# The order of the experts and the start of their stage, in a one-core attention and mixture-of-experts kernel

## The chip, the cores and the metric

One core of one Trainium2 chip runs the whole kernel. The metric is the device time of one execution in microseconds (us).

## The reference

Three blocks follow each other. The inputs are float32.

```python
# attention, 8 batches, 8 heads, 576 tokens, head size 64, 32 packs
p_packed = softmax(p @ k.T / 8) @ v          # 32 packs attend to the tokens
out = softmax(q @ p_packed.T / 8) @ p_packed # tokens attend to the packs
x = out as [4608 tokens, 512]
# mixture of experts: 8 experts, one expert per token
e = argmax(x @ w_gate); gate = softmax(x @ w_gate)[e]
out = gate * (relu(x @ w1[e]) @ w2[e])       # w1: 512 x 1024, w2: 1024 x 512
# dense block
h = relu(x @ w_in); result = (s * h * h + b) @ w_out   # 512 x 2048 x 512
```

With the reference's inputs the gate sends whole batches to one expert: batch 0 with all its 576 tokens goes to expert 3, and the eight experts get 0, 576, 576, 576, 597, 490, 576 and 1217 tokens (worked out from the reference itself, not from the trace). Expert 0 is empty.

## The kernel before

**Attention.** The work goes in 16 units (`UNITS`), each half of a batch's heads (4 of 8). Step `it` of a software pipeline handles the scores of unit `it`, the second half of unit `it - 1` and the output of unit `it - 2`; TensorE (`iteration`, line 626), ScalarE (line 863), VectorE (the loop of `max_keys` to `out_x`) and GpSimd (lines 421 to 451) each run their own list of these steps, tied by semaphores. In step `it` TensorE first makes the scores of unit `it`, then turns the k of unit `it + 1` (`turn_k`, line 510), makes the scores of the packs, turns the rest of k and q (`turn_kq`), mixes (`mix_packs`, `mix_values`) and turns the rest of q. VectorE ends the softmax of the packs with `shift_packs`, which adds one to `shift_done`; after step `it` that semaphore is `it`. In every second step VectorE also finds each token's expert (`experts`) and its rank within that expert (`positions`), with sums that TensorE makes in `ranks`; GpSimd then scatters the token rows to `x_by_expert` in DRAM, six indirect DMAs for a batch (`scatter`, line 411).

**Loads.** All loads of the attention stage go through SyncE, which works its list strictly in order: for each unit `u` `load_k(u)`, `load_q(u)`, in some units one chunk of expert weights, and `load_v(u)` (lines 328 to 334). k, q and v have two buffers each. `load_v(u)` waits until TensorE has mixed the values of unit `u - 2`. A `chunk` (line 293) is 512 KB of weights and goes to one of two `weights_raw` buffers:

```python
def chunk(c_, n, src):
    need(sp, conv, n - 1)
    sp.dma_start(raw_view(c_, src), src).then_inc(raw_in[c_ % 2], 16)
```

so chunk `n` waits until `conv` is `n - 1`, that is until chunk `n - 2` has been split in two parts. In the attention stage ScalarE makes the high part (`round_high`) and GpSimd the low part (`round_low`, line 385), which adds one to `conv` and itself waits for `shift_done`. Before the change chunk `n` (0 to 6) is loaded at unit `2n + 2` and `round_low(n)` waits for `shift_done` of `2n + 2`.

**Experts.** After the last ranks VectorE works out tables (lines 1169 to 1205): how many slots of 128 tokens each expert has, where each slot's rows start, which weights it needs. Every expert gets at least one slot (line 1177, the maximum with 1), in the order 0 to 7. Then TensorE runs the slots: `slot_in`, `slot_up`, `slot_turn` and `slot_down`, 24 matmuls for up and 24 for down and 12 transposes, in a loop over slots (line 726). Two halves of `weights_split` hold the weights of two experts; GpSimd splits the next expert's 8 chunks (`split`) once the slots that used that half are done (`release`, line 461), and after the last experts those of `w_in` and `w_out`. The dense block follows.

## Time and profile before

| | us |
|---|---|
| median of 3 runs (1557.11 to 1561.43) | 1557.53 |
| the profiled execution, its own time | 1553.64 |
| span of the profile, first to last instruction | 1551.9 |
| TensorE busy in the span | 1458.8 (94%) |
| VectorE, ScalarE, GpSimd busy | 474.2, 480.3, 415.6 |

In the chain of work that ended last TensorE has 90% of the span. Cut by time the page falls in three: the attention stage up to some 206 us, where TensorE is busy six to eight tenths; the 40 slots of the experts, up to some 709 us; and the dense block, where TensorE is busy without a break. All of the change lies in the first, and at the border to the second.

### The profile page before, as it was taken

The numbers are of one execution on the slowest core, as the hardware profiler recorded it, in microseconds if no ns is written. First come the engines' busy times: TensorE is split into PE (matmuls) and PEld (weight loads), VectorE is DVE, ScalarE is ACT, GpSimd is POOL, SyncE is SP. The second block draws the span as 40 slices with busy tenths as digits, with TensorE's granted clock in tenths as the row PEclk, the third lists the DMA queues.
The fourth block names the chain that finished last, engine by engine and source line by source line (L and its number), as shares of the span: only waits on it lengthen the run. The fifth ranks groups of instructions, "written<-read, shape, count | busy, mean of one in ns | idle before, by whom it ended". The sixth has DMA issues, their size and how long they took to land.

```text
span 1551.9 us, 24717 instructions
## 1 busy us (share of the span) xinstructions
PE 1458.8 (94%) x8664; PEld 1174.5 (76%) x8665; DVE 474.2 (31%) x808; ACT 480.3 (31%) x973; POOL 415.6 (27%) x278
## 2 busy tenths in 40 slices
PE   6887369999999999998999999999999999999996
PEld 5655258888888888886888888888888888888885
DVE  3777621111111111113523232322323232332322
ACT  5666123333333333332222222222222222222221
POOL 0244678448266557104501010100101010010100
PEclk9899679999999999999999999999999999999998
DMA  9688345234243343212101010100101000000000
GB/s 309 220 264 250 120 147 159 87 108 133 70 141 108 109 122 115 81 48 90 61 14 42 7 41 14 38 10 14 41 8 41 14 34 14 14 27 0 27 1 27
DMA packets 52860, 122.93 MB, mean 79 GB/s; under 512 B 6609, under 2 KB 12753, under 8 KB 52817
## 3 DMA queue, kind: packets, MB, share of 16 engines
q1 hardware_dynamic: 33728, 79.21, 16.8%
q10 hardware_dynamic: 13136, 24.19, 5.1%
q0 software_dynamic: 5952, 18.92, 3.4%
q8 instruction: 31, 0.51, 0.1%
q14 instruction: 13, 0.10, 0.0%
HBM read 90.78 MB, written 31.52 MB: 79 GB/s over the span
## 4 chain that ended last, share of the span: by engine, by line
PE 90%; DVE 3%; issue 3%; DMA 1%; POOL 1%; ACT 1%; another core or an unknown queue 0%; SPq 0%; ACTq 0%; DVEq 0%; POOLq 0%
PE psum L674 18%; PE psum L676 18%; PE psum L675 18%; PE psum L750 8%; PE psum L748 8%; PE psum L749 8%; PE psum L718 2%; PE psum L507 1%; PE psum L683 1%; PE psum L736 1%; PE psum L568 1%; PE psum L547 1%; POOL x_by_expert L418 1%; PE psum L609 1%; PE psum L622 1%
## 5 line engine op out<-in xcount | busy, mean ns | idle before, releaser
L1241 DVE SCALAR_TENSOR_TENSOR s_r_r<-r_relu,s_col 128x512 f32<-128x512 f32 x144 | 116.1, 806 | 450.4 <-ACT r_relu L972 450.4
L482 POOL DMA_INDIRECT out_dram<-out_sb,out_row_of_y x36 | 36.0, 1001 | 747.2 <-ACT out_sb L982 739.0
L674 PE MATMUL psum<-weights_split,gT_hi 128*128 128x512 f32 x576 | 230.8, 401 | 2.3 <-DVE gT_lo L1243 2.2
L972 ACT ACTIVATE r_relu<-psum 128x512 f32<-128x512 f32 x144 | 86.1, 598 | 471.7 <-PE psum L750 456.9
L675 PE MATMUL psum<-weights_split,gT_hi 128*128 128x512 f32 x576 | 227.7, 395 | 0.0
L676 PE MATMUL psum<-weights_split,gT_lo 128*128 128x512 f32 x576 | 227.6, 395 | 0.0
L750 PE MATMUL psum<-yT_hi,weights_split 128*128 128x512 f32 x576 | 227.2, 394 | 0.0
L748 PE MATMUL psum<-yT_hi,weights_split 128*128 128x512 f32 x576 | 226.1, 393 | 0.1
L749 PE MATMUL psum<-yT_lo,weights_split 128*128 128x512 f32 x576 | 225.8, 392 | 0.0
L396 POOL TENSOR_TENSOR weights_split<-weights_raw,one 128x1024 fp32r<-128x1024 f32 x70 | 135.5, 1936 | 253.9 <-PE psum L676 242.7
L398 POOL TENSOR_TENSOR weights_split<-weights_raw,weights_split 128x1024 fp32r<-128x1024 f32 x70 | 170.0, 2428 | 5.5
L1243 DVE SCALAR_TENSOR_TENSOR gT_lo<-s_r_r,b_col,gT_hi 128x512 fp32r<-128x512 f32 x144 | 114.4, 794 | 114.1 <-ACT gT_hi L975 113.3
L975 ACT ACTIVATE gT_hi<-s_r_r,b_col 128x512 fp32r<-128x512 f32 x144 | 104.3, 724 | 126.9 <-DVE s_r_r L1241 121.1
L674 PE MATMUL psum<-weights_split,hT_hi 128*128 x320 | 130.6, 408 | 4.7 <-issue 4.7
L674 PE MATMUL psum<-weights_split,xT_hi 128*128 x320 | 130.9, 409 | 2.8 <-DVE xT_lo L1217 2.8
L1223 DVE TENSOR_TENSOR hT_lo<-psum,hT_hi 128x512 fp32r<-128x512 f32 x80 | 51.5, 686 | 265.9 <-ACT hT_hi L908 265.9
L674 PEld LDWEIGHTS psum<-weights_split,gT_hi 128*128 128x128 f32 x576 | 108.3, 188 | 28.0 <-issue 2.4
L676 PEld LDWEIGHTS psum<-weights_split,gT_lo 128*128 128x128 f32 x576 | 108.2, 188 | 26.2
L749 PEld LDWEIGHTS psum<-yT_lo,weights_split 128*128 128x128 f32 x576 | 108.4, 188 | 25.8
L676 PE MATMUL psum<-weights_split,xT_lo 128*128 x320 | 127.6, 399 | 0.0
L675 PE MATMUL psum<-weights_split,xT_hi 128*128 x320 | 127.4, 398 | 0.0
L675 PE MATMUL psum<-weights_split,hT_hi 128*128 x320 | 127.2, 398 | 0.0
(151 smaller groups left out, 1832.4 us busy)
## 6 DMA issues: line engine op xcount, KB each, us to landing
weights_raw<-in_moe_w_dram SPq DMA_DIRECT2D x64, 512.0 KB
x_slot<-x_by_expert ACTq DMA_DIRECT2D x40, 257.0 KB, 2.8
y_sorted<-y_slot ACTq DMA_DIRECT2D x40, 256.5 KB, 3.3
k_sb<-in_k_dram SPq DMA_DIRECT2D x16, 576.0 KB, 6.5
q_sb<-in_q_dram SPq DMA_DIRECT2D x16, 576.0 KB, 7.7
v_sb<-in_v_dram SPq DMA_DIRECT2D x48, 192.0 KB
y_tile<-y_sorted SPq DMA_DIRECT2D x32, 256.5 KB, 2.7
weights_raw<-in_moe_w_in_dram SPq DMA_DIRECT2D x8, 512.0 KB
```

The lines of the kernel that those rows point to most:

```text
L396: nc.gpsimd.tensor_tensor(hi, raw[c_ % 2][:], one[:].to_broadcast([P, CH]), ALU.mult).then_inc(hi_done, 1)
L398: nc.gpsimd.tensor_tensor(lo, raw[c_ % 2][:], hi, ALU.subtract).then_inc(conv, 1)
L674: nc.tensor.matmul(dst, lhs[0][:, col:col + P], rhs[0], start=first_, stop=False)
L675: nc.tensor.matmul(dst, lhs[0][:, col:col + P], rhs[1], start=False, stop=False)
L676: return nc.tensor.matmul(dst, lhs[1][:, col:col + P], rhs[0], start=False, stop=last_)
L748: nc.tensor.matmul(ps[:, HFB + f % 2, :], w[0], yT[0][:, k_, :], start=(k_ == 0), stop=False)
L749: nc.tensor.matmul(ps[:, HFB + f % 2, :], w[0], yT[1][:, k_, :], start=False, stop=False)
L750: last = nc.tensor.matmul(ps[:, HFB + f % 2, :], w[1], yT[0][:, k_, :], start=False, stop=(k_ == KD - 1))
L972: nc.scalar.activation(rel[:], ps[:, HFB + par, :], ACT.Relu).then_inc(rel_done, 1)
L975: nc.scalar.activation(gT[par][0][:], sq[par][:], ACT.Identity, bias=b_col[:]).then_inc(ghi_done, 1)
L1241: nc.vector.scalar_tensor_tensor(sq[par][:], rel[:], s_col[:], rel[:], ALU.mult, ALU.mult).then_inc(sq_done, 1)
L1243: nc.vector.scalar_tensor_tensor(gT[par][1][:], sq[par][:], b_col[:], gT[par][0][:], ALU.add, ALU.subtract).then_inc(glo_done, 1)
```

## The change

It does four things.

1. The weights loaded in the attention stage are those of the expert that has most tokens in batch 0 (`lead_expert`, on VectorE in step 5). SyncE reads that expert's number at unit 8. Its eight chunks are loaded at units 8 to 15, one at each unit, ahead of `load_v`; they are rounded by ScalarE in steps 9 to 16 and by GpSimd after `shift_done` has reached `9 + n`. No chunks are loaded at units 2 to 7.
2. Slot 0 holds the first 128 rows of that expert. SyncE loads them as soon as the scatters that can hold them have landed (`lead_count` works out in step 16 whether batches 0 to 5 are enough), ahead of the last ranks and the tables. The scatters of batches 6 and 7 are issued after the last ranks. `slot_up(0)` waits for no table.
3. The tables order the experts: the lead first, then by number, empty ones last and without a slot. There are two sets, `tables` (rows) and then `wtables` (weights). The loads of empty experts at the end repeat the last expert, whose slots they share.
4. The logits of the last batch are summed on VectorE rather than GpSimd; chunks 8 and 9 (the second expert's first two) are split by GpSimd like the others, no longer by ScalarE and VectorE.

```diff
--- before.py
+++ after.py
...
@@ -328,22 +366,34 @@
             for u in range(2, UNITS):
                 load_k(u)
                 load_q(u)
-                if u % 2 == 0:
-                    n = u // 2 - 1
-                    chunk(n, n, expert_chunk(0, n))
+                if u == UNITS - NCH:
+                    sp.wait_ge(lead_done, 2)
+                    lead_ = sp.value_load(lead_i[0:1, 0:1], min_val=0, max_val=E - 1)
+                    row = sp.value_load(lead_row[0:1, 0:1], min_val=0, max_val=(E - 1) * REG)
+                if u >= UNITS - NCH:
+                    n = u - (UNITS - NCH)
+                    chunk(n, n, expert_chunk(lead_, n))
                 load_v(u)
...
-                chunk(n % NCH, n, expert_chunk(n // NCH, n % NCH))
+
+            sp.wait_ge(need_done, 1)
+            sent = sp.value_load(sent_need[0:1, 0:1], min_val=BATCH_DMA, max_val=2 * BATCH_DMA)
+            for b in range(XBUFS):
+                sp.wait_ge(x_sent[b], 2 * BATCH_DMA if b < 2 else sent)
+            sp.wait_ge(t0_full, UNITS)
+            sp.wait_ge(t1_full, UNITS)
+            sp.dma_start(xin[:], rows_dram[bass.ds(row, P), :]).then_inc(xin_in, 16)
+            sp.wait_ge(wtables, 1)
+            second = sp.value_load(expert_of[0:1, 1:2], min_val=0, max_val=E - 1)
+            for n in range(EARLY, 2 * NCH):
+                chunk(n % NCH, n, expert_chunk(second, n % NCH))
             sp.dma_start(s_col[:], s_in.unsqueeze(0).to_broadcast([P, 1])).then_inc(sb_in, 16)
             sp.dma_start(b_col[:], b_in.unsqueeze(0).to_broadcast([P, 1])).then_inc(sb_in, 16)
 
 
             with sp.Fori(2, E) as e:
+                loaded = sp.value_load(expert_of[0:1, bass.ds(e, 1)], min_val=0, max_val=E - 1)
                 for c_ in range(NCH):
-                    chunk(c_, e * NCH + c_, expert_chunk(e, c_))
+                    chunk(c_, e * NCH + c_, expert_chunk(loaded, c_))
...
             def round_low(n):
 
                 pool.wait_ge(hi_done, n + 1)
-                pool.wait_ge(shift_done, 2 * n + 2)
+                pool.wait_ge(shift_done, min(UNITS - NCH + 1 + n, UNITS))
                 nc.gpsimd.tensor_tensor(part(0, 1, n * CH, CH), raw[n % 2][:], part(0, 0, n * CH, CH), ALU.subtract).then_inc(conv, 1)
...
-            round_low(0)
             pool.wait_ge(id_steps, 3)
             sum_logits(0)
-            round_low(1)
...
-                if b + 1 == B:
-                    for j in range(4):
-                        scatter(b - 1, j)
-                sum_logits(b)
+                if 3 <= b < B - 1:
+                    round_low(2 * b - 6)
+                if b + 1 < B:
+                    sum_logits(b)
...
-                    round_low(b + 1)
+                    if b >= 3:
+                        round_low(2 * b - 5)
                     scatter(b - 1, 2)
                     pool.wait_ge(xlg_done, u + 1)
                     scatter(b - 1, 3)
-            for j in range(4, J):
+            pool.wait_ge(pos_done, B)
+            for j in range(J):
                 scatter(B - 2, j)
             for j in range(J):
                 scatter(B - 1, j)
...
-            pool.wait_ge(conv, EARLY + 2)
-            for n in range(EARLY + 2, 2 * NCH):
+            for n in range(EARLY, 2 * NCH):
                 split(n % NCH, n, WBUF)
-            pool.wait_ge(tables, 1)
+            pool.wait_ge(wtables, 1)
...
             ranks(B - 1)
             pe.wait_ge(xa_done, UNITS)
-            pe.wait_ge(rank_read, B + 1)
-            pe.wait_ge(tables, 1)
...
-            before3 = pe.value_load(slots_m3[0:1, 0:1], min_val=N // P - 3, max_val=SLOTS - 3)
             slot_in(0)
             slot_up(0)
+            pe.wait_ge(rank_read, B + 1)
+            slot_turn(0)
             slot_in(1)
-            slot_turn(0)
-            with pe.Fori(1, before3 + 2) as s:
+            slot_down(0)
+            pe.wait_ge(wtables, 1)
+            before3 = pe.value_load(slots_m3[0:1, 0:1], min_val=N // P - 3, max_val=SLOTS - 3)
+            slot_up(1)
+            slot_in(2)
+            slot_turn(1)
+            with pe.Fori(2, before3 + 2) as s:
                 slot_up(s)
                 slot_in(s + 1)
                 slot_down(s - 1)
...
-                if it >= 2 and it % 2 == 0:
-                    round_high(it // 2 - 1)
+                if it > UNITS - NCH:
+                    round_high(it - (UNITS - NCH) - 1)
...
+            x_hi(0)
+            keep_columns(0, 0)
+            act.wait_ge(need_done, 1)
+            sent = act.value_load(sent_need[0:1, 0:1], min_val=BATCH_DMA, max_val=2 * BATCH_DMA)
+            for b in range(XBUFS):
+                act.wait_ge(x_sent[b], 2 * BATCH_DMA if b < 2 else sent)
             act.wait_ge(tables, 1)
             before3 = act.value_load(slots_m3[0:1, 0:1], min_val=N // P - 3, max_val=SLOTS - 3)
-
-            for sent in x_sent:
-                act.wait_ge(sent, BATCH_DMA * B // XBUFS)
-            load(0)
-            round_high(EARLY)
-            round_high(EARLY + 1)
-            x_hi(0)
-            keep_columns(0, 0)
             load(1)
             relu(0)
+            h_hi(0)
             x_hi(1)
             keep_columns(1, 1)
+            for sent in x_sent:
+                act.wait_ge(sent, 2 * BATCH_DMA)
             load(2)
-            h_hi(0)
...
+            def sum_last_logits():
+                b = B - 1
+                heads = lgx[:, b % 2]
+                dve.wait_ge(xlg_done, UNITS)
+                dve.wait_ge(lg_done, b)
...
+            def lead_expert():
+
+                dve.wait_ge(rank_read, 2)
+                nc.vector.reduce_max(lead_max[:], base[0:1, :], AX.X).then_inc(lead_steps, 1)
+                dve.wait_ge(lead_steps, 1)
+                nc.vector.tensor_scalar(lead_eq[:], base[0:1, :], lead_max[:, 0:1], None, ALU.is_equal).then_inc(lead_steps, 1)
+                dve.wait_ge(lead_steps, 2)
+                nc.vector.tensor_tensor(lead_eq[:], lead_eq[:], em8[0:1, :], ALU.mult).then_inc(lead_steps, 1)
+                dve.wait_ge(lead_steps, 3)
+                nc.vector.tensor_reduce(lead[:], lead_eq[:], AX.X, ALU.min).then_inc(lead_steps, 1)
+                dve.wait_ge(lead_steps, 4)
+                nc.vector.tensor_scalar_add(lead_i[:], lead[:], float(E)).then_inc(lead_done, 1)
+                nc.vector.tensor_scalar(lead_row[:], lead[:], float(E), float(REG), ALU.add, ALU.mult).then_inc(lead_done, 1)
+                nc.vector.tensor_scalar(lead_hot[:], em8[0:1, :], lead[:, 0:1], None, ALU.is_equal).then_inc(lead_steps, 1)
...
+            def lead_count():
+
+                dve.wait_ge(rank_read, B - 1)
+                dve.wait_ge(lead_steps, 5)
+                nc.vector.tensor_tensor(lead_part[:], base[0:1, :], lead_hot[:], ALU.mult).then_inc(lead_steps, 1)
+                dve.wait_ge(lead_steps, 6)
+                nc.vector.reduce_sum(lead_sum[:], lead_part[:], AX.X).then_inc(lead_steps, 1)
+                dve.wait_ge(lead_steps, 7)
+                nc.vector.tensor_scalar(few_first[:], lead_sum[:], float(2 * P), float(BATCH_DMA), ALU.is_lt, ALU.mult).then_inc(few_done, 1)
+                dve.wait_ge(few_done, 1)
+                nc.vector.tensor_scalar_add(sent_need[:], few_first[:], float(BATCH_DMA)).then_inc(need_done, 1)
 
...
                     out_logits(it - 2)
+                    if it == UNITS + 1:
+                        sum_last_logits()
                     out_x(it - 2, 2, xb_done)
+                if it == 5:
+                    lead_expert()
+                if it == UNITS:
+                    lead_count()
             positions(B - 1)
...
+            nc.vector.tensor_copy(values[:, 0, :], base[0:1, :])
+            nc.vector.tensor_copy(values[:, 1, :], eoff[0:1, :])
+            nc.vector.tensor_copy(values[:, 2, :], iota_f[0:1, 0:E])
+            step(nc.vector.tensor_scalar(key[:], base[0:1, :], 0.0, 16.0, ALU.is_equal, ALU.mult))
+            step(nc.vector.tensor_tensor(key[:], key[:], em8[0:1, :], ALU.add))
+            step(nc.vector.scalar_tensor_tensor(key[:], lead_hot[:], -64.0, key[:], ALU.mult, ALU.add))
+            step(nc.vector.tensor_tensor(less[:], key[:].unsqueeze(1).to_broadcast([1, E, E]),
+                                         key[:].unsqueeze(2).to_broadcast([1, E, E]), ALU.is_lt))
+            step(nc.vector.reduce_sum(place[:], less[:], AX.X))
+            step(nc.vector.tensor_tensor(at_place[:], place[:].unsqueeze(1).to_broadcast([1, E, E]),
+                                         iota_f[0:1, 0:E].unsqueeze(2).to_broadcast([1, E, E]), ALU.is_equal))
+            step(nc.vector.tensor_tensor(picked[:], at_place[:].unsqueeze(1).to_broadcast([1, 3, E, E]),
+                                         values[:].unsqueeze(2).to_broadcast([1, 3, E, E]), ALU.mult))
+            step(nc.vector.reduce_sum(ordered[:], picked[:], AX.X))
+            total, region_of, index_of = ordered[:, 0, :], ordered[:, 1, :], ordered[:, 2, :]
...
+            nc.vector.tensor_scalar(has[:], first_slot[:, 0:E], slots, None, ALU.is_lt)
+            step(nc.vector.tensor_scalar(none[:], first_slot[:, 0:E], slots, None, ALU.is_ge))
+            step(nc.vector.tensor_tensor(last_at[:], first_slot[:, 0:E], has[:], ALU.mult))
...
+            nc.vector.tensor_scalar(w_off[:], e_i[:], float(WBUF), None, ALU.mult).then_inc(wtables, 1)
 
             dve.wait_ge(tables, 1)
             before3 = dve.value_load(slots_m3[0:1, 0:1], min_val=N // P - 3, max_val=SLOTS - 3)
-            x_lo(0)
+            h_lo(0)
             x_lo(1)
-            h_lo(0)
             with dve.Fori(1, before3 + 2) as s:
                 x_lo(s + 1)
```

## Rows read from the trace of the kernel before

**Rows 1.** Page head, then busy time by stretch (columns in its first line), attention's end.
```profile
span 1551.9 us, 24717 instructions
core 0: us, PE busy (x) PEld busy (x) DVE busy (x) ACT busy (x) POOL busy (x), PEclk, DMA share, GB/s
150.00:250.00 100.00, 62.69 (x616) 49.91 (x617) 42.57 (x122) 26.51 (x60) 70.24 (x54) 0.76 0.46 143
```

**Rows 2.** Timeline of SyncE's queue, steps 10 and 11: start, length, line, transfer.
```profile
107.41 1.28 SPq L318 DMA_DIRECT2D v_sb<-in_v_dram  x3
108.78 0.38 SPq L306 DMA_DIRECT2D k_sb<-in_k_dram  x1
109.69 0.42 SPq L297 DMA_DIRECT2D weights_raw<-in_moe_w_dram  x1
115.20 1.41 SPq L318 DMA_DIRECT2D v_sb<-in_v_dram  x3
```

**Rows 3.** Timelines of GpSimd and SyncE, where a chunk does wait for rounding.
```profile
154.72 2.35 POOL L389 TENSOR_TENSOR weights_split<-weights_raw,weights_split 128x1024 fp32r<-128x1024 f32 x1 [4.48 <-DVE a L1102]
157.10 0.35 SPq L297 DMA_DIRECT2D weights_raw<-in_moe_w_dram  x1
```

**Rows 4.** Timeline of step 10 (even): TensorE turns k, VectorE, GpSimd rounds.
```profile
109.89 0.87 PE L507 MATMUL psum<-ident,k_sb 128*128 128x128 f32 x6
111.78 0.78 DVE L1094 STREAM_TRANSPOSE a<-psum 128x576 f32<-128x576 f32 x1 [0.27 <-PE psum L568]
115.64 2.36 POOL L389 TENSOR_TENSOR weights_split<-weights_raw,weights_split 128x1024 fp32r<-128x1024 f32 x1 [4.48 <-DVE a L1102]
```

**Rows 5.** Timelines of VectorE and GpSimd, odd steps 9 (first row) and 11.
```profile
105.81 0.92 POOL L418 DMA_INDIRECT x_by_expert<-x_rows,row_of_token_sb  x1 [3.83 <-DVE a L1102]
122.55 0.78 DVE L1094 STREAM_TRANSPOSE a<-psum 128x576 f32<-128x576 f32 x1 [1.65 <-remote]
125.28 0.92 POOL L418 DMA_INDIRECT x_by_expert<-x_rows,row_of_token_sb  x1 [3.76 <-DVE a L1102]
```

**Rows 6.** View of the tile k_sb: issue to landing of its 16 loads.
```profile
DMA to landing us min/median/max: 4.8/6.5/9.4
```

**Rows 7.** Timeline of TensorE, step 14: k of the last unit.
```profile
148.86 0.87 PE L507 MATMUL psum<-ident,k_sb 128*128 128x128 f32 x6
```

**Rows 8.** Work at the lower granted clock: a k turn, and attention's last stretch by windows.
```profile
99.28 1.51 PE L507 MATMUL psum<-ident,k_sb 128*128 128x128 f32 x6
166.00:180.00 14.00, 7.39 (x130) 5.75 (x130) 8.65 (x25) 2.39 (x6) 8.63 (x11) 0.50 0.38 115
```

**Rows 9.** Timelines from the last scatter of batch 5 to slot 0.
```profile
179.07 0.92 POOL L418 DMA_INDIRECT x_by_expert<-x_rows,row_of_token_sb  x1 [0.31 <-issue]
183.57 0.18 DVE L1114 TENSOR_SCALAR l2e<-psum 96x24 f32<-96x24 f32 x1 [6.56 <-remote]
188.37 0.62 PE L589 MATMUL psum<-expert_onehot,ones 96*96 96x48 bf16 x6
189.63 0.14 DVE L1174 TENSOR_SCALAR cnt_i<-counts_so_far 1x8 int32<-1x8 f32 x1
195.95 0.18 DVE L1205 TENSOR_TENSOR slot_y_row<-x_f,x 1x43 int32<-1x43 f32 x1
200.74 0.38 ACTq L894 DMA_DIRECT2D x_slot<-x_by_expert  x1
203.55 1.11 PE L683 MATMUL psum<-ident,x_slot 128*128 128x128 f32 x4 [14.55 <-DMA x_slot<-x_by_expert]
206.26 0.79 PE L674 MATMUL psum<-weights_split,xT_hi 128*128 x1 [1.59 <-DVE xT_lo L1217]
```

**Rows 10.** Timelines of the slots: two turns, and GpSimd released after an expert's last slot.
```profile
229.01 1.04 PE L718 MATMUL psum<-ident,h_relu 128*128 128x128 f32 x8
241.52 1.04 PE L718 MATMUL psum<-ident,h_relu 128*128 128x128 f32 x8
291.94 1.90 POOL L396 TENSOR_TENSOR weights_split<-weights_raw,one 128x1024 fp32r<-128x1024 f32 x1 [23.81 <-PE psum L676]
```

More of the change, by code:

```diff
@@ L103, in build @@
         eoff = sb("expert_region", [SP_, E])
+        lead_max = sb("lead_count", [1, 1])
+        lead_eq = sb("lead_is_max", [1, E])
+        lead = sb("lead_minus_8", [1, 1])
+        lead_hot = sb("lead_onehot", [1, E])
+        lead_i = sb("lead_expert", [1, 1], I32)
+        lead_row = sb("lead_region", [1, 1], I32)
+        lead_part = sb("lead_counts", [1, E])
+        lead_sum = sb("lead_count_of_6", [1, 1])
+        few_first = sb("lead_is_short", [1, 1])
+        sent_need = sb("sent_before_slot_1", [1, 1], I32)
         lower = sb("strictly_lower", [SP_, SP_], BF16)
@@ L236, in build @@
         tables = sem("tables")
+        few_done, need_done = sem("few_done"), sem("need_done")
+        lead_steps, lead_done, wtables = sem("lead_steps"), sem("lead_done"), sem("wtables")
         xin_in = sem("xin_in")
@@ L1213, in _ @@
-            round_low(EARLY)
-            round_low(EARLY + 1)
             def x_lo(s):
@@ L1223, in h_lo, with step @@
                     nc.vector.tensor_tensor(hT[1][:, cols], ps[:, THB + n, :], hT[0][:, cols], ALU.subtract).then_inc(hlo_done, 1)
+            x_lo(0)
+            done = [0]
+            def step(ins, mark=None):
+                done[0] += 1
+                ins.then_inc(rt, 1)
+                dve.wait_ge(rt, done[0])
+                if mark is not None:
+                    assert mark == done[0], (mark, done[0])
+            for n_ in nslot:
+                nc.vector.memset(n_[:, :, 0:E], 0.0)
```

151 lines of the change are left out of this document (98 added, 53 removed).

## The prediction

> **What bounds the kernel now.** I read the page first, then busy time by stretch, then the timelines of the attention stage. The profiled execution took 1553.6 us, its span is 1551.9 us, the median of the runs is 1557.5 us, 3.9 us above it. From 206 us on TensorE hardly stops: a slot follows a slot every 12.5 us, 229.01 to 241.52 [rows 10]. Before that it idles: in the 100 us from 150 us on it is busy 62.7 us at a mean granted clock of 0.76 [rows 1], and between its last ranks, ended at 188.99, and its first transpose of slot 0 at 203.55 it does nothing [rows 9]. So there is time to win at the border, and a slot to win from the empty expert. But the attention stage itself runs on loads that are issued just one step ahead, and the change touches their queue.
>
> **The loads of steps 10 to 14: the term that decides.** SyncE works its list in order. In the kernel before, v of unit 11 is issued at 107.41, k of unit 12 behind it at 108.78, then a chunk at 109.69, and v of unit 12 at 115.20 [rows 2]. The chunk waits for nothing there, because it asks for the low part of the chunk two before it, which is two pairs of steps old. Where it does have to wait, it goes the moment GpSimd ends: rounding ends at 154.72 + 2.35 = 157.07, the chunk is issued at 157.10 [rows 3].
>
> After the change chunk n stands in the list at unit 8 + n, ahead of that unit's v and the next unit's k and q. It waits for round_low(n - 2), and that waits for shift_done of 9 + (n - 2) = 7 + n, which VectorE gives near the end of step 7 + n. But k of unit 9 + n, behind it in the list, is needed early in step 8 + n. So for n = 2 to 6 the k that step 8 + n turns is not issued before step 7 + n is over and GpSimd has rounded. Until now it was issued a whole step earlier. The two buffers of k are of no use any more: each step from 10 to 14 pays the full way round.
>
> The way round, per step:
> - From the release R to the landing of k, called L. The chunk's issue takes some 0.47 and the three of v 1.37 (107.41 to 108.78), so k is issued at R + 1.85 [rows 2]. A k lands 6.5 after its issue at the median, 4.8 at the least, 9.4 at the most [rows 6]; that makes 8.35, 6.65 and 11.25. These k had v ahead of them, not a chunk as well; its 512 KB at the 300 GB/s or so that the chip moves here would add 1.7, less the 0.47 counted, and 9.6 comes out. The queue is idle before R, which speaks for less. I take L = 8.9, with 7 and 10.5 as ends.
> - From the landing to the next release. In an even step the k turn starts at 109.89 and the rounding at 115.64, which takes 2.36: 5.75 + 2.36 + 0.1 = 8.2 [rows 4]. In an odd step VectorE's transpose comes 1.9 behind the k turn (109.89 to 111.78 [rows 4]); the scatter starts 2.73 behind that (122.55 to 125.28 [rows 5]), takes 0.92, and the new place of round_low is behind it: 0.1 + 1.9 + 2.73 + 0.92 + 0.16 + 2.36 = 8.2 too.
>
> So 17.1 us a step. The first release: the scatter of step 9 starts at 105.81 [rows 5], + 0.92 + 0.16 + 2.36 = 109.25. The fifth k lands at 109.25 + 5 x 8.9 + 4 x 8.2 = 186.55 and is turned 0.1 later; before, the turn of step 14 was at 148.86 [rows 7]. The stage is **37.8 later** (28.3 with L = 7, 45.8 with 10.5). Chunk 7 delays only v of unit 15, which step 15 wants last: no cost beyond this.
>
> TensorE's clock: at the lower level (1.2 GHz) the k turn took 1.51 against 0.87 [rows 8, 4], and in 166 to 180, where TensorE was busy 7.4 of 14 us, the granted clock was 0.50 [rows 8]. The new steps are busy some 7 of 17 us. The k turn and the scores behind it lie on the way round, and both slow down in that ratio: 1.1 a step, 5.5 for five. I take **+3** (0 to 6).
>
> The Trainium skill has rules for both terms. Its page "DMA: Bandwidth & Descriptors", Specifications and Anatomy of one DMA, gives some 2 us fixed and 358 GB/s from HBM for a core; chunk, v and k are 1.7 MB, so L would be an estimated 6.7 and the whole change some 11 us cheaper than I say. The trace speaks against it: v and k alone, 1.18 MB, took 7.9 from v's issue (1.37 + 6.5), where that rule gives 5.3. The Trainium skill's page "TensorE: Matmul & The Clock Gate", HAM oscillation, says that a matmul loop which waits for DMA between bursts restarts slow each time; by it the clock's term is 5.5, not 3. The row of 166 to 180 agrees.
>
> **The early steps.** Three chunks less at units 2 to 6 and lead_expert's seven small operations in step 5 (0.15 to 0.2 each, some 1.3): a gain of 0 to 3 against a loss of 0 to 1.3. I count 0. lead_count adds four dependent operations to VectorE in step 16, where the last mix waits for VectorE: **+0.9**. The last logits on VectorE cost some 0.5 on its chain and take 1.4 off GpSimd.
>
> **The border.** Before, slot 0 waits for all scatters and the tables, its load goes at 200.74, the transposes at 203.55, slot_up(0) at 206.26 [rows 9]. After, the rows of slot 0 are in DRAM once batch 5's last scatter (179.07 before) has landed, some 183; loaded by 186; so slot_in(0) waits only for the last ranks. These end at 188.37 + 0.62 = 189.0, or some 4 earlier if the 6.56 us for which VectorE stood before 183.57 with its input there go away [rows 9]; nothing in the profile names what held it. I take 188.1. slot_up(0) is 2.7 behind (203.55 to 206.26): 190.8, 15.5 earlier. Not all is kept. VectorE starts the tables only then: 6.5 as before (189.63 to 196.13), and 8 dependent steps of 0.22 more, less one reduction: to 198.9. Row load of slot 1: 0.6 and 2.8: 202.3. VectorE goes on with the second set, some 18 steps and two long ones: 5.5, to 204.4, before it does h_lo(0) and x_lo(1) (some 2.5): 206.9. So slot_down(0) runs 206.3 to 212, slot_up(1) and what follows 7.2 to 219.2. The same point (third slot_up) was behind the turn of 229.01, at 229.8 [rows 10]. **-10.6** (-7 to -15). The scatters of batches 6 and 7, now behind the last ranks, end some 7 us later than before; slot 2's load waits for them until some 208 and is wanted at 218, so they are covered.
>
> **The slot.** The empty expert's slot goes: one period, 12.51 [rows 10]. **-12.5**. The second expert's chunks are split from some 208 on, eight of 4.3 us, and are first wanted with slot 5 at 257: covered by the lead's five slots. Later experts keep 5 slots (62.6 us) for 35 us of splitting; GpSimd waited 23.81 us before 291.94 for a slot to end [rows 10], so a repeated load for the empty place is covered too.
>
> **The sum.** 37.8 + 3 + 0.9 - 10.6 - 12.5 = +18.6. On the profiled 1553.6 that is 1572.2; with the 3.9 to the median, **1576.1**; I say 1576.
>
> **The rivals.** (a) *The way round is shorter than I price it.* L near 6.7, the least landing there is [rows 6], and no slow clock: 26.6 + 0.9 - 23.1 = +4.4, 1562; speaks for it that the queue is empty at R. (b) *The loads stay hidden*, faster: if k were still ahead by a step the change is worth 0.9 - 10.6 - 12.5 = -22.2, 1535. It needs that the order of the list does not hold SyncE, against rows 3; it decides as soon as the five steps cost less than 22 us together, L below 5.8, which is under the least way of 6.65. (c) *More comes on top*: the odd steps keep the 1.65 us for which VectorE stood before 122.55 [rows 5], the longer code of VectorE stands at more places, L is 10.5: 1590 and more. (d) *The slot does not go*, because the empty expert is served after all: +12.5, 1588; rows 10 and the reference's counts speak against it.
>
> **How the numbers follow.** My case, +8 to +32: 0.68. (a), 1553 to 1565: 0.13, more than half of it within 0.3%. (b) 0.10. (c) and (d) 0.09. The range 1557 to 1590 leaves out (b), a part of (a), and the top of (c). 0.3% is 4.7 us, about what a measurement tells from no change: faster 0.11, same 0.08, slower 0.81.
>
> **What would show it.** In the profile after: SyncE's chunk 2 issued some 0.03 after a round_low's end, not behind q of unit 10; k turns of TensorE in steps 10 to 14 that wait for DMA, 17 us apart; attention's output ending some 40 us later; slot_up(0) some 3 us after the last ranks' end, not 17; 39 slots, not 40; all slots 12.5 us. Wrong I am if the k turns of steps 10 to 14 keep the 19.5 us a pair of before.

## The result, and the profile after

The changed kernel takes 1591.81 us (median, 1587.11 to 1594.89) against 1557.32 beside it: a ratio of 1.0218 (1.0195 to 1.0241), 34 us slower. The forecast was 1576, range 1557 to 1590, so the direction held and the size did not: 34.5 by the medians where 18.6 was forecast, and by the two profiled executions 36.7 (1590.36 against 1553.64). The working below uses the latter. In the experiments a ratio compares a kernel with runs of the kernel before that were made beside it, so two changed kernels are compared by their ratios.

First SyncE's queue in the steps where the chunks now stand. This is its timeline (start, length, line, transfer), with GpSimd's rounding from its own, answering to [rows 2, 3]:

```profile
112.45 2.37 POOL L439 TENSOR_TENSOR weights_split<-weights_raw,weights_split 128x1024 fp32r<-128x1024 f32 x1
114.99 0.34 SPq L335 DMA_DIRECT2D weights_raw<-in_moe_w_dram  x1
115.38 1.37 SPq L356 DMA_DIRECT2D v_sb<-in_v_dram  x3
116.86 0.37 SPq L344 DMA_DIRECT2D k_sb<-in_k_dram  x1
...
130.45 2.37 POOL L439 TENSOR_TENSOR weights_split<-weights_raw,weights_split 128x1024 fp32r<-128x1024 f32 x1 [11.70 <-ACT weights_split L902]
132.99 0.34 SPq L335 DMA_DIRECT2D weights_raw<-in_moe_w_dram  x1
```

The chunk goes 0.17 us after the rounding has ended, v behind it, k behind v: the chunk's wait holds k back. What TensorE and SyncE waited for says the same. First TensorE's view of waits from 100 to 250 us (us in total, times, longest), then that of SyncE's queue from 95 to 215 us:

```profile
PE psum L556 <- DMA k_sb<-in_k_dram: 41.1, 5, 9.2
```
```profile
SPq L335 <- POOL weights_split L439: 97.3, 6, 20.8
```

In the kernel before TensorE had no wait for k in that view at all. SyncE there waited once for rounding from 95 to 160 us, 8.9 us, and that was for the chunk at 157.10 [rows 3], behind the last k, q and v. The chain of waits that ends last runs through all five loads (start, length, what it waited for):

```profile
116.86 6.26 DMA k_sb<-in_k_dram
...
134.91 8.07 DMA k_sb<-in_k_dram
...
153.86 6.53 DMA k_sb<-in_k_dram
...
172.11 8.13 DMA k_sb<-in_k_dram
...
191.11 5.96 DMA k_sb<-in_k_dram
```

The chunks go at 114.99, 132.99, 151.90, 170.13, 189.16: a mean of 18.5 us apart. The turn of the fifth k, which was at 148.86 [rows 7], is here:

```profile
197.21 1.09 PE L556 MATMUL psum<-ident,k_sb 128*128 128x128 f32 x4 [7.25 <-DMA k_sb<-in_k_dram]
```

Then the way from the last ranks to the slots, against [rows 9, 10]: TensorE's and VectorE's timelines.

```profile
236.70 0.62 PE L638 MATMUL psum<-expert_onehot,ones 96*96 96x48 bf16 x6
237.18 1.09 PE L730 MATMUL psum<-ident,x_slot 128*128 128x128 f32 x4
239.77 0.77 PE L721 MATMUL psum<-weights_split,xT_hi 128*128 128x512 f32 x1 [1.49 <-DVE xT_lo L1263]
...
255.59 0.17 DVE L1365 TENSOR_SCALAR weight_offset<-e_i 1x43 int32<-1x43 int32 x1 [0.53 <-DVE e_i L1364]
256.52 1.29 DVE L1269 TENSOR_TENSOR hT_lo<-psum,hT_hi 128x512 fp32r<-128x512 f32 x2 [0.76 <-issue]
...
257.91 0.77 PE L721 MATMUL psum<-weights_split,hT_hi 128*128 128x512 f32 x1 [3.74 <-issue]
...
273.86 0.49 PE L721 MATMUL psum<-weights_split,xT_hi 128*128 x1 [1.24 <-DVE xT_lo L1263]
```

slot_up(0) starts 2.4 us after the last ranks' end at 237.32, as forecast. Before slot_down(0) TensorE stands idle for 3.74 us. Its row names no releaser ("issue"), but h_lo(0), which stands behind VectorE's second tables, ends at 257.81, 0.10 us ahead of it; the run with h_lo early tests this. Busy time by stretch (columns in the first line) shows the price of the attention stage against [rows 1]:

```profile
core 0: us, PE busy (x) PEld busy (x) DVE busy (x) ACT busy (x) POOL busy (x), PEclk, DMA share, GB/s
100.00:150.00 50.00, 29.88 (x582) 21.52 (x578) 25.39 (x67) 20.05 (x39) 14.86 (x16) 0.76 0.41 131
150.00:200.00 50.00, 24.16 (x396) 16.50 (x394) 17.69 (x43) 16.52 (x33) 16.68 (x19) 0.73 0.55 173
```

No engine is busy for more than 30 of 50 us, and the DMA engines are less than 0.6 busy: this is waiting in a closed round (release, load, turn of k, rounding, next release), not a resource at its limit.

The last part is the dense block, whose code the change leaves alone. The view of the output tensor gives the 36 writes (shortest/median/longest ns, then the first and the last start); before, then after:

```profile
L482 POOL DMA_INDIRECT out_dram<-out_sb,out_row_of_y x36: 957/962/1458, 816.7 to 1541.9; - x36
```
```profile
L531 POOL DMA_INDIRECT out_dram<-out_sb,out_row_of_y x36: 954/960/1476, 847.8 to 1578.6; - x36
```

725.2 us from the first to the last, now 730.8.

Where the 36.7 us lie, from landmarks in both traces:

| stretch | forecast | measured | how |
|---|---|---|---|
| up to the first release | 0 | +5.7 | 114.99 against 109.25 worked out |
| way round, five steps, with the clock | +40.8 | +42.6 | turn of the fifth k 197.21 - 148.86 = 48.35, less 5.7 |
| to the end of the last ranks | +0.9 | 0.0 | 237.32 - 188.99 = 48.33 |
| border, to the third slot_up | -10.6 | -4.3 | 273.86 - 229.80 = 44.06, less 48.33 |
| one slot less | -12.5 | -12.5 | 39 slots, 12.53 us each |
| the other slots | 0 | +0.6 | 12.53 against 12.51 |
| dense block | 0 | +4.1 | last turn to the end, 847.3 against 843.2 |

Together 36.2; 0.5 is left over.

### The profile page after: what moved, and what is told of

Same layout as the page of the kernel before. It is cut to its first block, busy times and chain, and to the rows that moved or that the text cites. A ratio compares the mean times of both kernels' runs of the same rounds, so it can differ in the third digit from the quotient of the medians.

```text
span 1588.6 us, 24556 instructions
## 1 busy us (share of the span) xinstructions
PE 1469.1 (92%) x8604; PEld 1174.9 (74%) x8605; DVE 478.9 (30%) x855; ACT 474.7 (30%) x961; POOL 424.0 (27%) x279
## 4 chain that ended last, share of the span: by engine, by line
PE 87%; DVE 4%; DMA 3%; issue 3%; POOL 1%; ACT 1%; SPq 1%; ACTq 0%; another core or an unknown queue 0%; POOLq 0%; DVEq 0%
PE psum L721 18%; PE psum L723 17%; PE psum L722 17%; PE psum L807 8%; PE psum L805 8%; PE psum L806 8%; DMA k_sb<-in_k_dram 2%; PE psum L769 2%; PE psum L556 2%; PE psum L730 1%; PE psum L793 1%; PE psum L617 1%; PE psum L658 1%; DMA q_sb<-in_q_dram 1%; POOL weights_split L439 1%
## 5 line engine op out<-in xcount | busy, mean ns | idle before, releaser
L531 POOL DMA_INDIRECT out_dram<-out_sb,out_row_of_y x36 | 36.5, 1015 | 752.6 <-ACT out_sb L1039 744.4
L446 POOL TENSOR_TENSOR weights_split<-weights_raw,one 128x1024 fp32r<-128x1024 f32 x72 | 139.2, 1933 | 219.3 <-PE psum L723 209.9
L448 POOL TENSOR_TENSOR weights_split<-weights_raw,weights_split 128x1024 fp32r<-128x1024 f32 x72 | 174.7, 2426 | 5.6
L721 PE MATMUL psum<-weights_split,hT_hi 128*128 (+1 forms) x312 | 128.6, 412 | 8.7 <-issue 8.7
L721 PEld LDWEIGHTS psum<-weights_split,gT_hi 128*128 128x128 f32 x576 | 108.2, 188 | 29.6 <-issue 3.8
L721 PE MATMUL psum<-weights_split,xT_hi 128*128 (+1 forms) x312 | 127.1, 407 | 2.7 <-DVE xT_lo L1263 2.7
L807 PEld LDWEIGHTS psum<-yT_hi,weights_split 128*128 128x128 f32 x576 | 108.4, 188 | 26.4
L723 PEld LDWEIGHTS psum<-weights_split,gT_lo 128*128 128x128 f32 x576 | 108.3, 188 | 26.2
L805 PEld LDWEIGHTS psum<-yT_hi,weights_split 128*128 128x128 f32 x576 | 108.1, 188 | 25.9
L722 PEld LDWEIGHTS psum<-weights_split,gT_hi 128*128 128x128 f32 x576 | 108.3, 188 | 24.8
```

What stands on the lines that cost most here:

```text
L446: nc.gpsimd.tensor_tensor(hi, raw[c_ % 2][:], one[:].to_broadcast([P, CH]), ALU.mult).then_inc(hi_done, 1)
L448: nc.gpsimd.tensor_tensor(lo, raw[c_ % 2][:], hi, ALU.subtract).then_inc(conv, 1)
L721: nc.tensor.matmul(dst, lhs[0][:, col:col + P], rhs[0], start=first_, stop=False)
L722: nc.tensor.matmul(dst, lhs[0][:, col:col + P], rhs[1], start=False, stop=False)
L723: return nc.tensor.matmul(dst, lhs[1][:, col:col + P], rhs[0], start=False, stop=last_)
L805: nc.tensor.matmul(ps[:, HFB + f % 2, :], w[0], yT[0][:, k_, :], start=(k_ == 0), stop=False)
```

## The experiments

**Chunks two steps later.** The same work and the same bytes, but chunk n stands in unit 10 + n, where the rounding it asks for is two steps old.

```
-                if u == UNITS - NCH:
+                if u == UNITS - NCH + 2:
                     sp.wait_ge(lead_done, 2)
...
-                if u >= UNITS - NCH:
-                    n = u - (UNITS - NCH)
+                if u >= UNITS - NCH + 2:
+                    n = u - (UNITS - NCH + 2)
                     chunk(n, n, expert_chunk(lead_, n))
                 load_v(u)
+            for n in (NCH - 2, NCH - 1):
+                chunk(n, n, expert_chunk(lead_, n))
```

> The changed kernel, with one thing moved: chunk n of the lead's weights stands in SyncE's list at unit 10 + n, not 8 + n (chunks 6 and 7 behind the last v). Rounding is unchanged, the same bytes move in the same steps. Theory (the list holds SyncE: k waits behind a chunk that waits for rounding): the way round of five steps, 42.8 us in the profile, goes; the time falls from some 34 us above the kernel before to 6 below it, or to 12 below if the 5.6 us lost before step 9 were chance. k turns of steps 10 to 14 are again 19.5 us a pair apart. Rival (the doubled weight traffic in steps 8 to 15 fills the DMA engines): the bytes are still there, so the time stays 25 to 35 us above the kernel before.

Measured: 1551.11 us, ratio **0.9934** (0.9909 to 0.9959), 44 us below the changed kernel by the ratios. TensorE waits for no k. SyncE's queue:

```profile
95.56 0.37 SPq L344 DMA_DIRECT2D k_sb<-in_k_dram  x1
96.02 0.38 SPq L349 DMA_DIRECT2D q_sb<-in_q_dram  x1
96.60 0.34 SPq L335 DMA_DIRECT2D weights_raw<-in_moe_w_dram  x1
107.16 1.28 SPq L356 DMA_DIRECT2D v_sb<-in_v_dram  x3
108.55 0.37 SPq L344 DMA_DIRECT2D k_sb<-in_k_dram  x1
```

The chunk follows q within 0.6 us and k goes out a step ahead again. So the price was the wait's place in the list, not the traffic. The rest of the change, with this undone, makes the kernel 0.7% faster than before.

**The list alone.** The kernel before, with only the new places of the chunks and of their rounding, and the old expert 0.

```
-                if u % 2 == 0:
-                    n = u // 2 - 1
+                if u >= UNITS - NCH:
+                    n = u - (UNITS - NCH)
                     chunk(n, n, expert_chunk(0, n))
...
-                pool.wait_ge(shift_done, 2 * n + 2)
+                pool.wait_ge(shift_done, min(UNITS - NCH + 1 + n, UNITS))
```

> The kernel before with only the place of the chunks taken from the change: chunks of expert 0 at units 8 to 15 ahead of v, rounding as in the change; no lead, tables and slot 0 as before. Theory: the whole way round of five steps is paid and nothing is won at the border: 40 to 48 us above the kernel before (42.8, and up to 5 for the steps before). Rival (the rest of the change costs, for instance the waits and the longer code at its own places): less than 25 above.

Measured: 1598.4 us, ratio **1.0248** (1.0228 to 1.0268), some 38 us more than before by the medians, just under the 40 to 48 expected (48.1 by the two profiled executions). Its chain of waits has the same five loads:

```profile
114.86 6.95 DMA k_sb<-in_k_dram
133.38 8.03 DMA k_sb<-in_k_dram
153.09 5.71 DMA k_sb<-in_k_dram
170.49 7.61 DMA k_sb<-in_k_dram
189.09 5.88 DMA k_sb<-in_k_dram
```

From the issue of unit 9's v to the end of the last ranks took 146 us here (90.48 to about 236.8) and 145.5 in the changed kernel, against 101.2 before and 104.1 with the chunks later. The list alone carries the whole loss of the attention stage.

**Rounding twice.** In the changed kernel GpSimd makes each low part twice; the second repeats the first, so nothing of the result changes.

```
+                nc.gpsimd.tensor_tensor(part(0, 1, n * CH, CH), raw[n % 2][:], part(0, 0, n * CH, CH), ALU.subtract).then_inc(again, 1)
+                pool.wait_ge(again, n + 1)
                 nc.gpsimd.tensor_tensor(part(0, 1, n * CH, CH), raw[n % 2][:], part(0, 0, n * CH, CH), ALU.subtract).then_inc(conv, 1)
```

> The changed kernel, with GpSimd making each low part in the attention stage twice, 2.4 us more before each release. Theory: each of the five k loads of steps 10 to 14 is released 2.4 later after the one before it, 12 us on top of the changed kernel, some 46 above the kernel before. Rival (traffic bounds these steps): GpSimd is idle 11 us a step there, so nothing is added, some 34 above.

Measured: 1605.31 us, ratio **1.0298** (1.0278 to 1.0319), 12.5 us above the changed kernel by the ratios. Both roundings of a step are in the chain, and the loads of k go 20.2 us apart (115.83, 135.70, 156.27, 175.76, 196.54) in place of 18.6; that is 6.5 for four, and the first goes 28.6 us behind unit 9's v in place of 25.0, so that 10.1 us are seen up to the fifth load, and 13.7 up to the end of the last ranks (159.2 from unit 9's v in place of 145.5). Step two's pair of roundings and its load:

```profile
128.82 2.36 POOL weights_split L440
131.26 2.35 POOL weights_split L442
135.70 7.27 DMA k_sb<-in_k_dram
```

The step does not grow by the full 2.4 us: from the landing to the next chunk it is 2.2 us longer at the mean, but the loads landed 0.6 us sooner. GpSimd stands idle for most of the span, and yet a few us more of its work in these steps come out at the end.

**Chunks one step later.** As the first experiment, with chunk n in unit 9 + n.

> The changed kernel with each weight chunk of the attention part one step later, half way to the kernel with two steps. By the theory of the closed way round (queue waits for the rounding that frees the buffer, the rounding follows the turn of k, that k was issued behind the queue's last wait), the round now spans two steps: the k issued just behind a wait is turned about 9.0 us later and the next release follows 8.2 to 9 us after the turn, 17 to 18 us for two steps, which is less than the 19.4 us that two steps take anyway. So the stall goes almost entirely: ratio 0.993 to 1.000, k landing with the queue at most 1 to 2 us late in single steps. The rival, that the loads in the later steps cost by their traffic, would give a value half way between the changed kernel and the one two steps later (1.022 and 0.993): about 1.008.

Measured: 1548.76 us, ratio **0.9956** (0.9937 to 0.9976). Half the shift brings nine tenths of the gain: a round over two steps fits, as the theory of the closed round has it, and the value of 1.008 half way lies outside the interval. SyncE still waits for rounding, but nothing needs what is behind it yet (its waits from 95 to 165 us):

```profile
SPq L335 <- POOL weights_split L440: 41.5, 5, 12.6
```

These 41.5 us of waiting in the queue cost 3 us by the ratios, which is within the noise. From unit 9's v to unit 15's v it took 65.9 us, against 60.1 to 64.1 in the six traces with the chunks two steps later and 58.6 to 61.5 in the two traces of the kernel before.

**The slot kept.** With the chunks two steps later, the empty expert gets one slot again, so that 40 run.

```
-            step(nc.vector.tensor_copy(nslot[0][:, 0, E:], cnt_i[:]))
+            step(nc.vector.tensor_scalar(nslot[0][:, 0, E:], cnt_i[:], 1.0, None, ALU.max))
```

> The kernel with the chunks two steps later, but an empty expert keeps its slot, so that 40 slots run in place of 39. It tells what the dropped slot is worth. If a slot is worth its whole period, since TensorE works through all of them without a stand (12.53 us from turn to turn in the trace of the changed kernel), the time is that of the kernel with the chunks two steps later plus 12.5 us: a ratio to the kernel before of 0.9934 + 12.5/1560 = 1.001. If the empty slot had lain beside other work, the ratio stays at 0.993. Between the two, the slot's weight loads and rounding would have hidden a part of it.

Measured: 1586.05 us, ratio **1.0196** (1.0175 to 1.0217): 41 us more by the ratios, not 12.5. Neither theory held. TensorE's waits name most of the rest:

```profile
PE psum L807 <- POOL weights_split L450: 21.7, 1, 21.7
```

The new tables put the empty expert last. Its single slot covers 12.5 of the some 35 us in which GpSimd splits the next eight chunks, here the first of the dense block. By the two profiled executions all of it is seen: they differ by 42.6 us, and from the last turn of the slots to the first output it took 136.0 us in place of 106.5, 29.5 more, which with one slot of 12.5 makes 42.0. The 29.5 are the 21.7, a second wait of 3.5 in place of 1.9 and work at a lower granted clock (0.50 to 0.52 from 735 to 745 us).

**The slot kept in its place.** The same, but the key no longer sends empty experts behind the others (its 16.0 becomes 0.0).

> The kernel with the chunks two steps later, the empty expert keeps its slot as in the run before, but it is no longer ordered behind all others: it keeps its place by index. In the run before, the empty expert came last with its single slot, and TensorE stood 21.7 us at the first products of the dense block for weights that GpSimd still had to split; that made the kept slot cost 35 us in place of 12.5. If that stand came from the last place alone, it is gone here and the time is that of the kernel with the chunks later plus one slot period of 12.5 us (ratio 0.9934 + 0.0080 = 1.001). If a short expert stalls wherever it stands, the stand moves to the slots after it and the ratio stays above 1.01.

Measured: 1581.31 us, ratio **1.0162** (1.0142 to 1.0181). The idle time moves with the short expert, as the second theory had it: it is gone from the dense block, and between 260 and 400 us stands instead

```profile
PE psum L723 <- POOL weights_split L450: 16.8, 1, 16.8
```

So an expert with one slot stalled the one behind it in both places that were tried. In the kernel before it does not: there expert 0, which has no tokens, is the first, and the view of TensorE's waits has no such row. So dropping the slot has two values: 12.5 us against the kernel before, 36 to 41 against the same kernel with the lead first. Of the 36 us in this run, 12.5 and 16.8 are seen. In the profiled executions 3.9 more lie before the third slot_up (229.64 against 225.71) and 3.5 between the last turn and the first output, where the next run shows how far single executions differ.

**h_lo early.** With the chunks two steps later, VectorE does h_lo(0) in the middle of the second tables.

```
             step(nc.vector.tensor_tensor(cut_at[:], cut_at[:], first_slot[:, 0:E], ALU.subtract))
+            h_lo(0)
...
-            h_lo(0)
             x_lo(1)
```

> The kernel with the chunks two steps later, and the two subtractions of h_lo for slot 0 stand in the middle of VectorE's second tables in place of behind them. In the changed kernel slot_down(0) stood 3.74 us for them (3.63 with the chunks later). If that queue order is what gave back a part of the gain at the border, slot_down(0) starts about 4 us sooner, slot_up(1) some 3 to 4 us sooner, and the ratio falls by 0.002 to 0.003 against the kernel with the chunks later (0.9934 to about 0.991). The rival: slot_up(1) waits for the second tables anyway, which the two subtractions make 1.4 us later, or TensorE's clock is lower by then; then the gain is under 1 us, a ratio within 0.001 of 0.9934.

Measured: 1544.49 us, ratio **0.9938** (0.9917 to 0.9959), which can't be told from 0.9934. The trace shows the step itself. slot_down(0), first with the chunks later alone, then with h_lo early; slot_up(0) had begun at 191.64 and 191.66:

```profile
209.78 0.77 PE L723 MATMUL psum<-weights_split,hT_hi 128*128 128x512 f32 x1 [3.63 <-issue]
```
```profile
205.52 0.78 PE L723 MATMUL psum<-weights_split,hT_hi 128*128 128x512 f32 x1
```

The idle time is gone, so h_lo was what slot_down(0) waited for, and the third slot_up is at 221.65 against 225.71, the last turn of the slots at 689.5 against 693.3. But the first output comes at 799.5 against 799.8. At the change from slots to dense block TensorE's granted clock fell in this execution and not in the other. Busy time by stretch (TensorE, clock, DMA share, GB/s), chunks later alone, then h_lo early, then the run with the slot kept in its place, which has no early h_lo:

```profile
695.00:705.00 10.00, 7.85 (x34) 1.00 0.08 29
705.00:715.00 10.00, 8.07 (x35) 1.00 0.36 127
```
```profile
695.00:705.00 10.00, 10.00 (x38) 0.84 0.07 26
705.00:715.00 10.00, 8.05 (x28) 0.83 0.30 107
```
```profile
734.00:744.00 10.00, 10.00 (x38) 0.84 0.07 26
744.00:754.00 10.00, 8.05 (x29) 0.83 0.30 107
```

Two stretches of 10 us at 0.84 and 0.83 take 3.3 us, about what was gained. The drop is not tied to the edit, since the third kernel has the same one without it. In all fourteen traces TensorE stands idle for 3.6 to 3.8 us right behind the last turn. From that turn to the first output it then took 106.5 us in two traces, the changed kernel and the chunks later alone, where the clock stayed at 1.00, 107.6 to 108.3 in seven, where it fell once, and 109.0 to 110.0 in four (the run with the slot kept last is left out, for its 21.7 us). So the execution used for comparison was a lucky one; what decides whether the clock falls, these runs do not show. The theory's 4 us are seen at the border and can't be told in the time.

**The dense block: TensorE's loop.** These two kernels ask whether the slot that the change writes out on TensorE ahead of its loop lengthens the dense block: the first experiment with the loop from slot 1 as before, and the kernel before with the loop from slot 2.

```
-            slot_up(1)
-            slot_in(2)
-            slot_turn(1)
-            with pe.Fori(2, before3 + 2) as s:
+            with pe.Fori(1, before3 + 2) as s:
```

> The kernel with the chunks two steps later, and TensorE's loop over the slots starts at slot 1 as in the kernel before, with slot_down(0) inside it, so that TensorE's program is shorter by one written-out slot. It is about the dense block at the end, whose code the change leaves alone and which nevertheless took 4.1 us longer (847.3 against 843.2 us), with 50 packets on the instruction queue in place of 31. If the written-out slot on TensorE is the cause, the packets fall to about 31, a group of the dense block takes 80.5 us in place of 81.2, and the time falls by some 4 to 5 us (ratio about 0.990 to 0.991, less what the later slot_down(0) costs, which I put at 0 to 2 us since slot_up(1) waits for the tables in both orders). If the cause lies elsewhere in the change, packets and group stay at 50 and 81.2 and the ratio at 0.993 or above.

> The kernel before with one slot more written out on TensorE (slot 1 ahead of the loop, which starts at 2); the order of the work is the same. If the written-out slot is what lengthens the dense block, its group takes 81.2 us in place of 80.5, the instruction queue shows about 50 packets, and the time rises by 4 to 5 us (ratio 1.003). If not, the ratio is 1.000, with 31 packets and 80.5 us.

Measured: 1543.23 us, ratio 0.9932 (0.9906 to 0.9958), the same as without the edit; and 1556.49 us, ratio 1.0000 (0.9983 to 1.0018). First to last output takes 729.9 and 724.5 us: neither moved. The instruction queue's packets fell to 22 and 23 (from 50 and 31) without any effect, so they are no cause either.

**The dense block: the tiles alone.** The kernel before, with nothing but the declarations of the change's 36 small tiles.

```
+        lead_max = sb("lead_count", [1, 1])
+        lead_eq = sb("lead_is_max", [1, E])
...
+        wsum = sb("wsum", [1, SLOTS], scope=c)
```

> The kernel before with nothing of the change but the declarations of its 36 small tiles, none of which any instruction uses: they only move the tiles declared behind them to other addresses in the on-chip memory (those from which TensorE loads its weights in the dense block among them). The dense block's code is the same in all kernels, yet from its first to its last output it took 725.2 us before, 724.8 and 724.5 in two other traces with that layout, and 730.8, 731.2, 731.5, 731.1, 730.7 and 729.9 in the traces with the change's tiles and code. If the addresses are the cause, this kernel shows about 731 us there and 5 to 6 us more in all (ratio 1.0035). If the cause lies in the instructions that the change adds (their place in the program), it shows 725 us and a ratio of 1.000.

Measured: 1562.71 us, ratio **1.0032** (1.0017 to 1.0048), and for the output

```profile
L518 POOL DMA_INDIRECT out_dram<-out_sb,out_row_of_y x36: 957/963/1175, 821.9 to 1551.8; - x36
```

729.9 us. Tiles that no instruction touches cost 5 us (3 to 7 by the interval). All they can change is where the other tiles lie.

**The tiles 512 bytes up.** h_lo early, and one unused tile of 160 bytes more, so that the tiles of slots and dense block lie 512 bytes above their old place in place of 352.

```
+        sb("pad", [1, 40])
         expert_of = sb("expert_of_load", [1, E], I32)
```

> The kernel with the chunks two steps later and h_lo early, and one unused tile more, declared just ahead of the table of loads. The change's declarations move the tiles of the slots and of the dense block (hT, xT, gT, yT, from which TensorE loads its weights) up by 352 bytes, each small tile taking 32; the unused tile takes 160, so that they now lie 512 bytes above their place in the kernel before. The run with the declarations alone had shown the longer dense block (729.9 us from its first to its last output, against 724.5 to 725.2 with the old layout) and a ratio of 1.0032. If what counts is where these tiles lie within some small stride (512 bytes or a divisor of it), the dense block falls back to about 725 us and the time by 5 to 6 us, from a ratio of 0.9938 to about 0.990. If other tiles count (the attention tiles stay 320 bytes up) or another stride, the dense block stays at 730 to 731 us and the ratio at 0.993 or 0.994.

Measured: 1539.96 us, ratio **0.9887** (0.9864 to 0.9910), the fastest kernel of this case.

```profile
L534 POOL DMA_INDIRECT out_dram<-out_sb,out_row_of_y x36: 959/963/1226, 805.3 to 1531.2; - x36
```

725.9 us again, although the tiles declared further ahead stay moved. So the place of the tiles declared behind the pad is the cause, and a move of 512 bytes leaves it without effect where one of 352 does not. That this means a stride of 512 bytes or a divisor of it is argued, not shown; which stride and which of the tiles (yT, gT or the outputs' buffer) was not tried.

## Why the prediction was right in sign and wrong in size

The mechanism was right, and four terms of the sum were too small: the time of the first release, the border (its second tables above all), the dense block, which stood at nothing, and a little of the way round.

**The way round: right.** That the chunk's wait holds back k is shown by the first four experiments. L, the time from the release to the landing, was set at 8.9; the five, from the chunk's issue, were 8.1, 10.0, 8.5, 10.1 and 7.9, a mean of 8.9. The Trainium skill's page "DMA: Bandwidth & Descriptors", by which L was an estimated 6.7, is too low here; its fixed 2 us stands there for transfers that GpSimd issues, and these go through SyncE. From the landing to the next release I had 8.2, and it was 9.9, 8.9, 9.7 and 8.9. That is 4.6 us more than four times 8.2, where the clock's term allowed 3. In these steps, at a granted clock of 0.50, the k turn took 1.54 and the scores behind it 1.21 (0.87 and 0.72 at full clock). By this VectorE's transpose, which follows them, began 2.8 behind the k turn in place of 1.9: 0.9 in each of the four, 3.6 together. In the even steps the rounding also waited 0.7 us longer, for ScalarE's high part (L902 in its row above) where I had VectorE, a wait that the sum did not have. The Trainium skill's page "TensorE: Matmul & The Clock Gate", HAM oscillation, has such a loop start slow after each wait for DMA; the trace agrees, with 1.5 us for the k turn in all five steps. The clock's part came to 3.6, nearer to my 3 than to the 5.5 that I had estimated by the page.

**The first release: wrong by 5.7.** I took the time of the kernel before, 109.25, for the start of the stall. It came at 114.99. The issue of unit 9's v tells how much of it was there already: 87.83 before, 91.83 after, so 4.0. A second trace of the kernel before has 86.03, and the run that rounds twice, whose code is that of the changed kernel up to there, has 87.21; 4.3 of these 4.6 us lay between those two traces at unit 4's v already (40.74 against 36.47), ahead of any of the moved chunks. So most of the 4.0 is the spread of single executions. Whether chunks 0 and 1, now at units 8 and 9, take a part is open: the three traces that have them there show 87.21 to 91.83, five with the same early code but without them 85.12 to 87.49. The other 1.7 lie behind that issue, where VectorE stood 2.70 before 98.36 for something the profile does not name. The range should have held this spread.

**The early steps and lead_count:** 0 and 0.9 were forecast, and nothing measured can be told from that spread. The ranks did not end 4 us sooner either, which I had half allowed for the stand of 6.56 [rows 9]: from the fifth k's turn to the end of the last ranks it took 40.1 us before and 40.1 after.

**The border: the failed term.** slot_up(0) came 2.4 us after the ranks, 14.8 us sooner than by the old order, against 15.5 forecast. But from the end of the ranks to the third slot_up it took 36.5 us; I had 31.1 from 188.1. That is 10.5 given back in place of 4.9. The step that failed is the second tables: I gave them 5.5 us, 18 steps of about 0.2 and two long ones, and they took 8.0 (247.8 to 255.8). In their last six operations VectorE stood 2.2 us in all for the operation before (0.71, 0.25, 0.26, 0.44 and 0.53), on top of the work of 0.17 to 0.46 each. h_lo(0) behind them set slot_down(0), 20.6 behind the ranks in place of 18.2. It then took 7.6 in place of 5.7, since its first nine products came 0.43 apart in place of 0.23, at a granted clock of 0.50 (258 to 262 us); and from its end to the third slot_up it was 8.4 in place of 7.2. With h_lo early the third slot_up came 4.1 us sooner, but slot_down(0) was just as slow (7.8, again 0.43 apart), so its slowness does not come from the idle 3.74 us alone.

**The slot: right** as a difference to the kernel before, 12.5. That its worth rests on the order of experts I had not seen: the two runs with the slot kept cost 36 to 41.

**The dense block: missing.** I counted it at nothing, since its code is the same. It was 4.1: 5.6 more between the outputs, which the runs with tiles alone and tiles moved show to be the layout, less 1.5 up to the first output (106.5 against 108.0), where TensorE's clock fell in the trace before and by luck not in this one. No row of the trace before could have given it, but the change does declare eleven small tiles ahead of the ones that moved.

**The sum.** Of the 18 us between 18.6 and 36.7, the first release makes 5.7, the border 6.3, the way round with its clock 1.8, the dense block 4.1. Rival (a), a shorter way round, falls with the five L, of which the least was 7.9, and (b), loads still hidden, with the 41.1 us of waits for k; (d) falls with the 39 slots. (c), more on top, is where the time came to lie, but of its reasons L at 10.5 and 1.65 us in the odd steps were not among the causes; two of the four causes, the first release and the dense block, stood in no rival. The forecast of the time between the profiled execution and the median, 3.9, came out 1.5 and hid 2.4 of the miss.

## What to carry to other kernels

A queue that is worked in order passes every wait on to what is behind it: before moving a transfer in it, ask for each wait how many steps old its event is then, and count the whole round (release, issue, landing, use, next release) against as many steps as it spans. One step of slack took 41 us away here at the same bytes. Work on a critical engine's queue is to be put where its consumer needs it, small as it is (h_lo behind a chain of table steps), and a short unit in a row of prefetched ones can stall the one that follows. When a stretch with unchanged code changes its time, look at what the change did to the addresses.

## What I had not expected of the hardware

- The place of tiles in the on-chip memory: unused tiles, which moved the others up by 320 to 352 bytes, made the dense block 0.65% longer (729.9 against 725.2 us, TensorE at clock 1.00 in both) and the kernel 0.3%; 512 bytes in place of 352 brought 725.9. All fourteen traces fall in one of two groups: five at 724.5 to 725.9 (the old layout and the one moved by 512), nine at 729.9 to 731.5.
- The packets of the instruction queue (50, 31, 22 and 23 in four kernels) went with no difference in time.
- A single execution's attention stage can be over 4 us earlier or later with the same code: unit 9's v was issued at 91.83 in the changed kernel and at 87.21 in one with the same code up to there.
- At the same border, behind the same idle 3.6 to 3.8 us, TensorE's granted clock stayed at 1.00 in some executions and fell in others: 106.5 to 110.0 us for the same work.
